# Where the first block's weight pieces of the second MoE lie, and when they are split

### What is the reference?

```python
def _moe2_ref(x, w_in, w_out, alpha):      # x: 1536 x 512, w_in: 512 x 2048, w_out: 2048 x 512
    h = x @ w_in
    g = np.maximum(h, 0.0) + alpha * np.minimum(h, 0.0)
    return (g @ w_out).astype(np.float32)
```

### Which lines change?

Block 0's pieces are put where the pieces of the values' weights of the up stage lay (`val_hi`, `val_lo`), and ScalarE and VectorE split the sums of block 0 before `x2_lower(b, 0)` and no longer behind or inside it. On ScalarE they also stand before the rounding of w2_out's chunk.

```diff
+        def in_parts(j):
+
+            return (val_hi, val_lo) if j == 0 else (in_hi[j % 2], in_lo[j % 2])
...
             def round_quarters(b, j):
 
-                slot = buf = j % 2
+                slot, hi = j % 2, in_parts(j)[0]
 
                 act.wait_ge(w_in[slot], w2_in_there(b, j))
-                if j < 2:
-
-                    act.wait_ge(down_ok, 2 * KB * b + (6 if j == 0 else 8))
+                if j == 0:
+
+                    act.wait_ge(uprod_ok, 7 * UP_SPLIT * (b + 1))
+                elif j == 1:
+
+                    act.wait_ge(down_ok, 2 * KB * (b + 1))
...
                 round_quarters(b, 0)
+                round_sums(b, 0)
                 round_w2_out(b, 0)
                 x2_lower(b, 0)
-                round_sums(b, 0)
                 for part in ("t2", "t3", "t4"):
                     x2_sum(b, 0, part)
...
                 quarters_low(b, 0)
-                x2_lower(b, 0)
                 sums_low(b, 0)
-                x2_lower(b, 1)
+                for k in range(2):
+                    x2_lower(b, k)
```

More of the change, by code:

```diff
@@ L1113, in round_quarters @@
             def round_quarters(b, j):
-                slot = buf = j % 2
+                slot, hi = j % 2, in_parts(j)[0]
                 act.wait_ge(w_in[slot], w2_in_there(b, j))
-                if j < 2:
-                    act.wait_ge(down_ok, 2 * KB * b + (6 if j == 0 else 8))
+                if j == 0:
+                    act.wait_ge(uprod_ok, 7 * UP_SPLIT * (b + 1))
+                elif j == 1:
+                    act.wait_ge(down_ok, 2 * KB * (b + 1))
                 else:
                     act.wait_ge(prod_ok, 7 * (BLOCKS * b + j - 1))
-                nc.scalar.activation(in_hi[buf][:, 0:2 * PIECE], w_raw[:, slot, 0:2 * PIECE], ACT.Copy)
-                nc.scalar.activation(in_hi[buf][:, piece("a22")], w_raw[:, slot, 3 * PIECE:4 * PIECE],
+                nc.scalar.activation(hi[:, 0:2 * PIECE], w_raw[:, slot, 0:2 * PIECE], ACT.Copy)
+                nc.scalar.activation(hi[:, piece("a22")], w_raw[:, slot, 3 * PIECE:4 * PIECE],
                                      ACT.Copy).then_inc(inhi_ok, 1)
@@ L1130, in round_sums @@
                 act.wait_ge(sum_ok, 4 * (BLOCKS * b + j + 1))
-                nc.scalar.activation(in_hi[j % 2][:, 3 * PIECE:7 * PIECE], sums[:, :, :].rearrange("p s n -> p (s n)"),
+                nc.scalar.activation(in_parts(j)[0][:, 3 * PIECE:7 * PIECE], sums[:, :, :].rearrange("p s n -> p (s n)"),
                                      ACT.Copy).then_inc(inhi_ok, 1)
@@ L1562, in quarters_low @@
             def quarters_low(b, j):
-                slot = buf = j % 2
+                slot, (hi, lo) = j % 2, in_parts(j)
                 dve.wait_ge(inhi_ok, 2 * (BLOCKS * b + j) + 1)
[L1567 to L1570, removed]
+                nc.vector.tensor_tensor(lo[:, 0:2 * PIECE], w_raw[:, slot, 0:2 * PIECE],
+                                        hi[:, 0:2 * PIECE].bitcast(fp32), ALU.subtract)
+                nc.vector.tensor_tensor(lo[:, piece("a22")], w_raw[:, slot, 3 * PIECE:4 * PIECE],
+                                        hi[:, piece("a22")].bitcast(fp32), ALU.subtract).then_inc(inlo_ok, 1)
             def sums_low(b, j):
                 dve.wait_ge(inhi_ok, 2 * (BLOCKS * b + j) + 2)
-                nc.vector.tensor_tensor(in_lo[j % 2][:, 3 * PIECE:7 * PIECE], sums[:, :, :].rearrange("p s n -> p (s n)"),
-                                        in_hi[j % 2][:, 3 * PIECE:7 * PIECE].bitcast(fp32), ALU.subtract).then_inc(inlo_ok, 1)
+                hi, lo = in_parts(j)
+                nc.vector.tensor_tensor(lo[:, 3 * PIECE:7 * PIECE], sums[:, :, :].rearrange("p s n -> p (s n)"),
+                                        hi[:, 3 * PIECE:7 * PIECE].bitcast(fp32), ALU.subtract).then_inc(inlo_ok, 1)
             def product(b, j, name):
@@ L2018, in quarter_product @@
                 product(psum[:, block_bank(j, name), 0:HALF],
-                        [(tuple(w[j % 2][:, at + k * P:at + k * P + P] for w in (in_hi, in_lo)), x2_part(b, x, k))
+                        [(tuple(w[:, at + k * P:at + k * P + P] for w in in_parts(j)), x2_part(b, x, k))
                          for k in range(2)], not onto, True, onto).then_inc(prod_ok, 1)
```

### Where does the old version spend its time?

How to read it: one execution, slowest core, us unless ns; L and a number is a source line. 1 busy time by engine, 2 the same in 40 slices (tenths; PEclk the granted TensorE clock), 3 DMA queues, 4 the chain that set the end, 5 groups by cost and what they waited for, 6 DMA issues and landing times.

```text
span 819.3 us, 12565 instructions
## 1 busy us (share of the span) xinstructions
PE 791.2 (97%) x4484; PEld 738.1 (90%) x4484; DVE 619.6 (76%) x1042; ACT 444.4 (54%) x860; POOL 364.1 (44%) x314
## 2 busy tenths in 40 slices
PE   6999999999999989999999999999899999999998
PEld 5899999999988989999988888899899999888886
DVE  5999999999996878831399778649677118988864
ACT  3888888888886437652352342233577234432241
POOL 3342443442414667674544432147675635443320
PEclk9999999999999999999999999999999999999999
DMA  8954654563401102321313123041122232122102
GB/s 181 204 133 107 133 137 106 131 137 81 95 1 52 52 27 58 92 58 58 111 38 102 52 69 111 2 132 56 44 77 66 74 94 78 52 76 79 52 26 78
DMA packets 98750, 67.88 MB, mean 83 GB/s; under 512 B 31640, under 2 KB 86936, under 8 KB 98688
## 3 DMA queue, kind: packets, MB, share of 16 engines
q1 hardware_dynamic: 97056, 66.67, 31.1%
q10 hardware_dynamic: 1568, 0.39, 0.2%
q0 software_dynamic: 64, 0.00, 0.0%
HBM read 45.10 MB, written 3.15 MB: 59 GB/s over the span
## 4 chain that ended last, share of the span: by engine, by line
PE 73%; DVE 14%; ACT 7%; issue 3%; DMA 1%; POOL 1%; SPq 0%; ACTq 0%; DVEq 0%; POOLq 0%
PE psum L1857 17%; PE psum L1859 17%; PE psum L1858 17%; PE psum L1753 9%; PE psum L1835 6%; ACT prob L937 3%; PE psum L1814 3%; PE psum L1811 3%; ACT pt_hi L911 2%; DVE xs L1448 2%; DVE g_lo L1632 1%; DVE in_lo L1575 1%; DVE xs L1458 1%; DVE t_lo L1525 1%; DVE sf L1440 1%
## 5 line engine op out<-in xcount | busy, mean ns | idle before, releaser
L1279 DVE TENSOR_TENSOR pt_lo<-psum,pt_hi 128x384 fp32r<-128x384 f32 x192 | 97.3, 547 | 11.1 <-ACT pt_hi L911 10.0
L911 ACT ACTIVATE pt_hi<-psum 128x384 fp32r<-128x384 f32 x192 | 83.8, 489 | 33.7 <-PE psum L1753 31.0
L937 ACT ACTIVATE prob<-psum,rbias 128x768 f32<-128x768 f32 x96 | 95.9, 999 | 5.2 <-DVE rbias L1294 5.2
L1286 DVE TENSOR_REDUCE negmax<-psum 128x1 f32<-128x768 f32 x96 | 90.9, 947 | 0.0
L829 POOL TENSOR_TENSOR w_lo<-w_raw,w_hi 128x1024 fp32r<-128x1024 f32 x22 | 55.2, 2512 | 80.2 <-ACT w_hi L962 80.2
L1753 PE MATMUL psum<-ident,prob 128*128 128x128 f32 x576 | 82.8, 280 | 7.2 <-ACT prob L937 6.9
L1753 PEld LDWEIGHTS psum<-ident,prob 128*128 128x128 f32 x576 | 63.8, 141 | 22.0 <-ACT prob L937 17.6
L1857 PE MATMUL psum<-w_hi,g_hi 128*128 128x512 f32 x192 | 76.0, 396 | 0.1
L1858 PE MATMUL psum<-w_lo,g_hi 128*128 128x512 f32 x192 | 75.9, 396 | 0.0
L1859 PE MATMUL psum<-w_hi,g_lo 128*128 128x512 f32 x192 | 75.8, 395 | 0.0
L840 POOL TENSOR_TENSOR w_lo<-w_out_raw,w_hi 128x512 fp32r<-128x512 f32 x32 | 43.3, 1375 | 67.3 <-ACT w_hi L1144 67.3
(11 more groups left out here) (221 smaller groups left out, 2229.6 us busy)
## 6 DMA issues: line engine op xcount, KB each, us to landing
w_out_raw<-moe_w_out SPq DMA_DIRECT2D x32, 256.0 KB, 2.9
w_raw<-moe_w_in SPq DMA_DIRECT2D x32, 256.0 KB, 3.8
w_raw<-moe_w_gate SPq DMA_DIRECT2D x24, 256.0 KB, 3.2
w_raw<-moe_w_val SPq DMA_DIRECT2D x24, 256.0 KB, 3.3
w_raw<-moe_w_out SPq DMA_DIRECT2D x32, 192.0 KB, 2.7
ka<-tk_hi SPq DMA_DIRECT2D x30, 192.0 KB
raw_k<-k SPq DMA_DIRECT2D x16, 192.0 KB, 3.3
raw_v<-v SPq DMA_DIRECT2D x8, 384.0 KB, 3.3
```

The costliest lines, as they stand in the source:

```text
L911: nc.scalar.activation(pt_hi[:, at // GROUP % 2, 3 * hf:3 * hf + 3, t_cols(t)], u.rearrange("p (k n) -> p k n", k=3), ACT.Copy).then_inc(h ...
L937: nc.scalar.activation(prob[:, g % 2, :].rearrange("p (h n) -> p h n", h=2), psum[:, s0:s0 + 2, 0:HALF], ACT.Exp, bias=rbias[:, u, 0:1], s ...
L1279: nc.vector.tensor_tensor(pt_lo[part], u.rearrange("p (k n) -> p k n", k=3), pt_hi[part].bitcast(fp32), ALU.subtract).then_inc(lo_ok, 1)
L1286: nc.vector.tensor_reduce(negmax[:, u, 0:1], psum[:, s0:s0 + 2, 0:HALF], AX.XY, ALU.max, negate=True).then_inc(max_ok, 1)
```

### How long did it take before?

| | |
|---|---|
| timed, median of 3 runs | 820.43 us (818.98 to 823.56) |
| profiled execution, its own time | 821.16 us |
| its span | 819.3 us |
| TensorE (matmul) busy | 791.2 us, 97% |
| VectorE busy | 619.6 us, 76% |
| ScalarE busy | 444.4 us, 54% |
| GpSimd busy | 364.1 us, 44% |

### Faster or slower?

Run time went up by 0.81%.

The changed kernel takes 826.02 us (median of 12 runs, 824.56 to 831.73), the kernel before 820.49 us beside it (12 runs, 817.86 to 823.56). The ratio is 1.0081, with a 95% interval of 1.0059 to 1.0104. The medians are 5.5 us apart, the means 6.7 us (827.23 and 820.56 us), because a few executions of the changed kernel are long. The profiled execution of the changed kernel took 829.37 us, span 827.6 us; it is 3.3 us above the median, so stretches of the two traces are compared here by distance and not by the ends of the spans.

The account below looks back on a forecast made before the run. TensorE was taken to set the end nearly everywhere, but VectorE at the second MoE's head; +0.95 us a half, about +2 us for both, plus 0.1 to 0.3 us contention a half, predicted 822.6 us, range 820.0 to 825.2.

Parts of the forecast that it names:

- That VectorE sets the pace here and that its lateness becomes TensorE's: Head of the second MoE: VectorE works almost without pause from 403.8 us; whatever it does later, TensorE does later.
- The net cost of the order: VectorE ahead of block 1's p5: split of x 2.1 us later, 1.14 us falling away behind it, net +0.95 us a half.
- GpSimd's end of the sums: Block 0's sums, first half: GpSimd ends them at 404.6 us, so the moved split cannot fit into VectorE's idle time.
- ScalarE's 1.06 us: ScalarE's time for the high part of block 0's sums, taken from as many elements of w2_out; VectorE splits from 405.7 us.
- the removed 1.14 us: Behind VectorE's split of x: time that falls away there once the low part of block 0's sums has moved ahead.
- The contention: VectorE's subtractions beside GpSimd's split of w2_out and sums of block 1 are sometimes slower: 0.1 to 0.3 us a half.
- the strongest way to clearly slower: Contention hits four or five VectorE subtractions, over 1.2 us a half, giving 825 us; slower by over 0.5% had chance 0.10.
- That nothing is won on TensorE: Block 0's pieces: TensorE itself did not wait for them, so having them earlier wins nothing there.

### Why was the prediction wrong?

The change was forecast to cost about 2 us (822.6 us, at most 825.2), and it cost 5.5 us by the medians (826.02 us). The main cause of the measured outcome: by splitting block 0's sums first, VectorE frees the tile that GpSimd was waiting for, so GpSimd's sums for block 1 start right behind its split of w2_out and run beside VectorE's three subtractions t_lo, which make the low parts of t2 to t4 of the first lower x tile. These take 3.15 us in place of 1.72 us, in each half. When GpSimd alone was held back until they were done, they took 1.49 us and the kernel 821.64 us in place of 826.02 us.

- **That VectorE sets the pace here and that its lateness becomes TensorE's: right.** VectorE came 2.45 us late to the second lower x tile, and TensorE's pause ahead of product p2 grew by 2.44 us, in both halves. The link that joined the two was not seen: ScalarE's copy of p1 stands behind work that waits for VectorE. With the copy moved ahead, p2's pause shrank by 0.9 us, but product p5 of block 1 came only 0.45 us sooner (the kernel took 824.57 us), so the link sets where TensorE pauses more than how long.
- **The net cost of the order, 0.95 us a half: nearly right.** It was worked out from GpSimd's end of the sums, ScalarE's 1.06 us and the removed 1.14 us. VectorE's split of x was reckoned 2.1 us late and began 405.84 + 1.49 - 405.28 = 2.05 us late (the trace after runs 1.49 us ahead of the one before up to here). With GpSimd held back, so without the overlap, VectorE was 0.78 us late behind it, and the kernel 1.4 us slower than before (interval of the ratio 0.9996 to 1.0033), where 1.9 us had been reckoned. That it came out below 0.95 us has a reason that was not in the sum: the t_lo took 1.49 us then, and 1.72 us in the kernel before, where the first of them still met GpSimd.
- **The contention, "0.1 to 0.3 us a half": this step failed.** The mechanism was named, and also that the subtractions would run beside GpSimd's sums of block 1, but it was sized as a rest. It is the difference between 2.37 us of lateness at block 1 in the changed kernel and 0.78 us in the one with GpSimd held: 1.6 us a half, more than the order itself. The trace before had the size: 2.17 us for 512 columns beside GpSimd's split, where the same instruction took 0.68 us at 416.03 us, with GpSimd idle. The prediction quoted the 2.17 us itself, against 1.21 us for twice the columns, and wrote down 0.3 us; no row gave that term. The case called the strongest way to clearly slower (four or five subtractions hit, over 1.2 us a half, 825 us) is what happened, with three instructions in place of four or five and 1 us more; slower by over 0.5% was given one chance in ten.
- **That nothing is won on TensorE: right.** Its product p5 did not wait for block 0's sums before, so having their low part 3.1 us earlier (404.24 + 1.49 against 408.79 us) was of no use. With the pieces in the new place and both orders as before the kernel took 820.96 us, ratio 1.0014 (0.9998 to 1.003).
- **The rest, 0.7 us of the 5.5:** not taken apart. In the profiled execution the granted clock was 0.66 for 5 us behind the longer pause in the second half, and 1.00 there in the kernel before, which cost 1.4 us in that execution; nothing of this was in the sum.

Which subtractions GpSimd slows can be read off the traces. Those with both inputs in SBUF are slowed: the three t_lo take 1,100 ns each on average beside it, and 551 ns alone. That holds within one trace too: with GpSimd held back, its last sum runs beside the first t_lo of the second lower tile, which takes 1,010 ns, and the next two, with GpSimd idle, 545 and 547 ns. The x_lo of the same shape, with one input in PSUM, take about 0.55 us either way: in the changed kernel 549 and 558 ns beside GpSimd's split of w2_out, and 559 ns with GpSimd idle. Transfers by DMA do not explain the long t_lo: the DMA engines were 0.00 and 0.07 busy under the first of them, which took 1,127 ns. The Trainium skill, "SBUF — State Buffer", section "Who interferes with whom", says that a VectorE instruction with two SBUF inputs contends with a GpSimd instruction that reads SBUF, and that one with at most one SBUF input, outside VectorE's 2-port modes, does not. The traces agree with it: 1,100 against 551 ns, and 549 to 559 ns in either case.

### What carries over to other kernels?

When an instruction is moved ahead, look at what its semaphore releases, and at what runs beside that new work. Here GpSimd, 44% busy and off the path, cost more by working beside VectorE's burst, and no longer behind it, than the moved instruction did by being moved. An engine's idle time can protect its neighbour: a wait on GpSimd until VectorE had made its last SBUF-to-SBUF subtraction of a burst left 1.4 of the 5.5 us.

And price a contention by the slowest row that shows it, times the instructions that will overlap, before calling it small. Here that would have given more than came: the row had a factor of 3.2 (2.17 against 0.68 us), and the t_lo beside GpSimd's sums came to 2.0 (1,100 against 551 ns).

### What did the runs show of the hardware?

GpSimd is slowed as well by the overlap, though less: three of its four sums of 256 columns took 0.92 to 1.06 us there, and all four 0.74 us in the kernel before, where they ran behind the burst.

A longer pause of TensorE was followed once by a lower clock, and once by none: 0.66 over 5 us in the second half of the changed kernel's trace, 1.00 in its first half behind a pause of the same 2.7 us. TensorE was busy for 3.12 of the 5 us ahead of the dip. The pauses of 1.8 us and less ahead of p2 in the other traces were not followed by a dip there. A mean granted clock of 0.991 or less was seen in 4 of 12 executions of the changed kernel, in 2 of 23 of the kernel before and in none of the 32 of the four experiments, which fits the longer pause as the cause but does not show it: every trace has dips at other places, the one before for instance 0.69 from 575 to 580 us.
